# Attention rows and router logits from one matmul group, and another order of the first loads

**Profiler page.** The page is one execution under the profiler, slowest core; times in us unless marked ns, Lnnn a source line. Parts: engine busy times, 40 slices in busy tenths (PEclk is TensorE's granted clock), DMA queues, the critical chain, the costliest instruction groups (busy, mean ns, idle before and its releaser), DMA issues.

```text
span 363.0 us, 6930 instructions
## 1 busy us (share of the span) xinstructions
PE 349.9 (96%) x2628; PEld 315.2 (87%) x2628; DVE 231.5 (64%) x507; ACT 175.8 (48%) x299; POOL 72.6 (20%) x65
## 2 busy tenths in 40 slices
PE   6998999979999999999999999999999889999997
PEld 6887888869998989989899898898988677999986
DVE  6667888875574571854737638267181499988920
ACT  1334464422264572845627446455361789757422
POOL 4328588875000000000000000000020480000000
PEclk9999999967999999999999999999999999999999
DMA  7999997436309369385594764937331341101112
GB/s 217 420 420 414 412 410 266 173 130 225 112 7 343 123 242 326 119 281 181 199 346 123 262 226 141 353 125 253 112 87 45 106 133 41 60 29 58 60 43 102
DMA packets 30762, 70.11 MB, mean 193 GB/s; under 512 B 2320, under 2 KB 2832, under 8 KB 30224
## 3 DMA queue, kind: packets, MB, share of 16 engines
q1 hardware_dynamic: 26192, 59.25, 45.3%
q0 software_dynamic: 1920, 6.29, 5.3%
q10 hardware_dynamic: 2624, 4.22, 3.1%
HBM read 55.08 MB, written 14.68 MB: 192 GB/s over the span
## 4 chain that ended last, share of the span: by engine, by line
PE 84%; DMA 6%; ACT 3%; DVE 3%; issue 1%; POOL 1%; ACTq 0%; SPq 0%; POOLq 0%; DVEq 0%
PE bank L1161 79%; DMA qkv_sb<-qkv 6%; DVE w_raw L1104 2%; PE bank L1319 2%; PE bank L1219 2%; PE bank L1422 1%; POOL k_scaled L469 1%; PE bank L1236 1%; ACT w_raw L722 1%; ACT gate L720 1%; ACT x_all L730 1%; ACT w_sp L706 0%; PE bank L1366 0%; POOL q_scaled L464 0%; ACT w_raw L735 0%
## 5 line engine op out<-in xcount | busy, mean ns | idle before, releaser
L1161 PE MATMUL bank<-w_sp,h_sp 128*128 128x512 f32 (+1 forms) x480 | 107.3, 381 | 0.0
L1161 PEld LDWEIGHTS bank<-w_sp,h_sp 128*128 128x128 f32 x480 | 86.4, 188 | 16.7
L1161 PE MATMUL bank<-x_sp,w_sp 128*128 128x256 f32 x768 | 93.8, 283 | 0.1
L1161 PEld LDWEIGHTS bank<-x_sp,w_sp 128*128 128x128 f32 x768 | 93.1, 192 | 0.8 <-issue 0.3
L931 DVE TENSOR_TENSOR w_sp<-w_raw,w_sp 128x1024 fp32r<-128x1024 f32 x60 | 70.8, 1223 | 12.5 <-ACT w_sp L583 12.2
L583 ACT ACTIVATE w_sp<-w_raw 128x1024 fp32r<-128x1024 f32 x68 | 68.6, 1057 | 13.7 <-PE bank L1161 13.7
L1008 DVE SCALAR_TENSOR_TENSOR h_sp<-bank,h_sp 128x512 fp32r<-128x512 f32 x32 | 22.1, 690 | 62.9 <-ACT h_sp L623 61.9
L623 ACT ACTIVATE h_sp<-bank 128x512 fp32r<-128x512 f32 x32 | 19.1, 598 | 47.3 <-PE bank L1161 47.3
L1161 PE MATMUL bank<-w_sp 128*128 128x384 f32 x192 | 35.5, 338 | 3.0 <-ACT w_sp L706 1.5
L529 POOL DMA_INDIRECT x_all<-y_slots,early_u x3 | 3.1, 1049 | 172.7 <-DMA y_slots<-y_out 172.1
L1161 PEld LDWEIGHTS bank<-w_sp 128*128 128x128 f32 x192 | 33.3, 188 | 4.8 <-issue 2.1
(11 more groups left out here) (140 smaller groups left out, 403.1 us busy)
## 6 DMA issues: line engine op xcount, KB each, us to landing
w_raw<-w SPq DMA_DIRECT2D x32, 1024.0 KB, 5.5
qkv_sb<-qkv SPq DMA_DIRECT2D x22, 512.0 KB, 11.4
x_slots<-zeros SPq DMA_DIRECT2D x4, 1024.0 KB, 15.3
x_in<-x_slots SPq DMA_DIRECT2D x7, 512.0 KB, 7.0
y_slots<-y_out ACTq DMA_DIRECT2D x7, 512.0 KB, 5.7
out<-x_in SPq DMA_DIRECT2D x11, 256.0 KB, 2.0
w_raw<-w_val SPq DMA_DIRECT2D x1, 1024.0 KB, 5.3
w_raw<-w_out SPq DMA_DIRECT2D x1, 1024.0 KB, 7.1
```

What stands on the lines that cost most here:

```text
L1161: return nc.tensor.matmul(o, lhsT, rhs, start=start, stop=stop, skip_group_check=free)
```

**Starting point.**

| | before |
|---|---|
| time, median of 3 runs | 364.39 us (363.52 to 365.85) |
| profiled execution | 364.89 us, its span 363.0 us |
| TensorE busy | 349.9 us (96%) |
| VectorE busy | 231.5 us (64%) |
| ScalarE busy | 175.8 us (48%) |
| GpSimd busy | 72.6 us (20%) |
| mean granted TensorE clock of the span | 0.986 |
| HBM traffic | 55.08 MB read, 14.68 MB written |

**Task.**

```python
# 1. decayed linear attention, 2 batches x 8 heads x 768 positions x 64 channels
# 2. top-1 mixture of experts on its rows (1536 tokens x 512, 8 experts, F = 1024)
logits = np.einsum('bsd,de->bse', x, w_gate)
local_gate = 1.0 / (1.0 + np.exp(-np.einsum('bsd,de->bse', x, w_local).squeeze(-1)))
for b in range(B):
    prev_e = -1
    for s in range(S):
        fresh_e = int(np.argmax(logits[b, s]))
        if s == 0 or local_gate[b, s] < 0.5:
            e = fresh_e
        else:
            e = prev_e if prev_e >= 0 else fresh_e
        prev_e = e
        ls = logits[b, s] - logits[b, s].max()
        p = np.exp(ls)
        p /= p.sum() + 1e-09
        h = np.maximum(x[b, s] @ w1[e], 0.0)
        out[b, s] = p[e] * (h @ w2[e])
# 3. gate = sigmoid(causal 5-tap convolution of x); out = (gate * (x @ w_val)) @ w_out
```

**Patch.** The four transposes and the four 9-column matmuls of a tile become four matmuls whose moving operand is the identity with the router's columns beside it (128 + 9 columns). Each contraction block's logits are then a partial sum of its own, which a new VectorE reduction, `sum_logits`, adds up; only after it does ScalarE copy the rows. Tiles 2 and 3 are loaded ahead of the zero fill; two quarters of the fill go out behind tile 3 and two behind tile 4. GpSimd's first scatter moves one step later.

```diff
         def transpose_x / logits          (PE)
-                for d in range(DT):
-                    last = nc.tensor.transpose(ps_x[:, d * P:(d + 1) * P], xT[:, t % 2, d, :], ident[:, :])
-                last.then_inc(x_ok, 1)
-
-            def logits(t):
-                pe.wait_ge(xT_kept, t + 1)
...
-                for d in range(DT):
-                    last = mm(ps_logit[:, 0:E + 1], xT[:, t % 2, d, :], w_rt[:, d, :], d == 0, d == DT - 1)
-                last.then_inc(logit_ok, 1)
+            def rows_and_logits(t):
+                pe.wait_ge(xT_kept, t + 1)
+                if t == 0:
+                    pe.wait_ge(router_in, 16)
+                    pe.wait_ge(w_x_ok, 1)
+                if t:
+                    pe.wait_ge(x_kept, t)
+                for d in range(DT):
+                    last = mm(ps_x[:, d, 0:P + E + 1], xT[:, t % 2, d, :], w_x[:, d, :], d % 2 == 0, d % 2 == 1, True)
+                last.then_inc(x_ok, 1)
         the tile loop                     (PE)
                 if t >= 1:
-                    logits(t - 1)
+                    rows_and_logits(t - 1)
                 if t >= B:
                     between(t)
                 if t < KEPT:
                     keys_values(t)
-                if t >= 1:
-                    transpose_x(t - 1)
         keys_values                       (PE)
+                if t >= 2:
+                    pe.wait_ge(pick_ok, t - 1)
         VectorE
+            def sum_logits(t):
+
+                dve.wait_ge(x_ok, t + 1)
+                nc.vector.tensor_reduce(logit[:, t, :], ps_x[:, :, P:P + E + 1].rearrange("p d e -> p e d"), AX_X,
+                                        ALU.add).then_inc(logit_ok, 1)
...
-                nc.vector.max(top_v[:, q, :], ps_logit[:, 0:E])
-                link(nc.vector.tensor_copy(logit[:, t, :], ps_logit[:, 0:E + 1]))
-                nc.vector.tensor_scalar(fresh[:, q, :], ps_logit[:, E:E + 1], fresh_below[:, 0:1], None, ALU.is_lt)
+                nc.vector.max(top_v[:, q, :], logit[:, t, 0:E])
+                link(nc.vector.tensor_scalar(fresh[:, q, :], logit[:, t, E:E + 1], fresh_below[:, 0:1], None, ALU.is_lt))
...
+                if t >= 1:
+                    sum_logits(t - 1)
                 if t < KEPT:
                     add_state(t)
         ScalarE
+            nc.scalar.activation(w_x[:, :, 0:P], ident[:, :].unsqueeze(1).broadcast_to([P, DT, P]),
+                                 ACT.Copy).then_inc(w_x_ok, 1)
             def keep_x(t):
-                act.wait_ge(x_ok, t + 1)
+                act.wait_ge(logit_ok, t + 1)
         SyncE
             load_tile(0)
             load_tile(1)
+            load_tile(2)
+            load_tile(3)
...
+            sp.wait_ge(zeros_ok, 1)
+            sp.wait_ge(warm_ok, 1)
+            clear_slots(0)
+            clear_slots(1)
             for t in range(RING, TILES):
                 sp.wait_ge(xT_ok, t - RING + 1)
                 sp.wait_ge(scaled_ok, scaled_by(t - RING))
                 load_tile(t)
+                if t == RING:
+                    clear_slots(2)
+                    clear_slots(3)
         GpSimd
+                if t == 4:
+                    scatter(0)
-                if t >= 3:
+                if t >= 4:
                     scatter(t - 3)
```

More of the change, by code:

```diff
@@ L80, in moe_kernel @@
         no_add = sb("no_add", [P, P])
-        w_rt = sb("w_rt", [P, DT, E + 1])
+        w_x = sb("w_x", [P, DT, P + E + 1])
         conv_c = sb("conv_c", [P, DT, TAPS])
@@ L155, in moe_kernel @@
         prod1 = sb("prod1", [P, DT, SEQ])
-        bank = [ctx.enter_context(nc.psum_tensor(f"bank{i}", [P, 512], F32)) for i in range(8)]
+        bank = [ctx.enter_context(nc.psum_tensor(f"bank{i}", [P, 512], F32)) for i in (0, 1)]
+        two_banks = ctx.enter_context(nc.psum_tensor("bank2_3", [P, 1024], F32))
+        bank += [two_banks[:, 0:512], two_banks[:, 512:1024]]
+        bank += [ctx.enter_context(nc.psum_tensor(f"bank{i}", [P, 512], F32)) for i in range(4, 8)]
         ps_scores = [bank[0], bank[1]]
-        ps_x, ps_kv, ps_xT, ps_logit, ps_pick, ps_route = bank[2:8]
-        iota8_ps = ps_logit[:, 64:64 + E]
+        ps_x = two_banks[:, :].rearrange("p (d n) -> p d n", d=DT)
+        ps_kv, ps_xT, ps_pick, ps_route = bank[4:8]
+        iota8_ps = ps_kv[:, PAIRS * D:PAIRS * D + E]
+        ones8_ps = ps_kv[:, PAIRS * D + E:PAIRS * D + 2 * E]
         ones_ps = ps_pick[0:E, P:2 * P]
@@ L202, in moe_kernel @@
         xT_kept = sem("xT_kept")
+        w_x_ok = sem("w_x_ok")
         logit_ok = sem("logit_ok")
@@ L354, in _, with clear_slots @@
             load_tile(1)
-            sp.wait_ge(zeros_ok, 1)
-            sp.wait_ge(warm_ok, 1)
-            for n in range(SLOTS * DM // (P * UNIT)):
+            load_tile(2)
+            load_tile(3)
+            def clear_slots(n):
                 rows = SLOTS * P * UNIT // (SLOTS * DM)
@@ L361, in _ @@
                              zeros[:, :]).then_inc(slots_zero, 16)
-                if n < 2:
-                    load_tile(2 + n)
+            sp.wait_ge(zeros_ok, 1)
+            sp.wait_ge(warm_ok, 1)
+            clear_slots(0)
+            clear_slots(1)
             for t in range(RING, TILES):
@@ L555, in _ @@
         def _(act):
-            act.dma_start(w_rt[:, :, :], w_router).then_inc(router_in, 16)
+            act.dma_start(w_x[:, :, P:P + E + 1], w_router).then_inc(router_in, 16)
             act.dma_start(conv_c[:, :, :], conv_t).then_inc(conv_in, 16)
+            act.wait_ge(ident_ok, 2)
+            nc.scalar.activation(w_x[:, :, 0:P], ident[:, :].unsqueeze(1).broadcast_to([P, DT, P]),
+                                 ACT.Copy).then_inc(w_x_ok, 1)
             def keep_x(t):
-                act.wait_ge(x_ok, t + 1)
-                nc.scalar.activation(x_all[:, t, :], ps_x[:, :], ACT.Copy).then_inc(x_kept, 1)
+                act.wait_ge(logit_ok, t + 1)
+                nc.scalar.activation(x_all[:, t, :].rearrange("p (d n) -> p d n", d=DT), ps_x[:, :, 0:P],
+                                     ACT.Copy).then_inc(x_kept, 1)
             def keep_xT(t):
@@ L565, in keep_xT @@
                 if t >= 2:
-                    act.wait_ge(logit_ok, t - 1)
                     act.wait_ge(x_ok, t - 1)
@@ L837, in _ @@
             nc.vector.tensor_copy(iota8_ps, iota8[:, :])
+            nc.vector.memset(ones8_ps, 1.0)
             nc.vector.memset(ones_ps, 1.0)
@@ L869, in choose @@
                 dve.wait_ge(logit_ok, t + 1)
-                if t == B:
+                nc.vector.max(top_v[:, q, :], logit[:, t, 0:E])
+                link(nc.vector.tensor_scalar(fresh[:, q, :], logit[:, t, E:E + 1], fresh_below[:, 0:1], None, ALU.is_lt))
+                if t == B - 1:
                     nc.vector.memset(fresh_below[0:1, :], FRESH_BELOW)
-                nc.vector.max(top_v[:, q, :], ps_logit[:, 0:E])
-                link(nc.vector.tensor_copy(logit[:, t, :], ps_logit[:, 0:E + 1]))
-                nc.vector.tensor_scalar(fresh[:, q, :], ps_logit[:, E:E + 1], fresh_below[:, 0:1], None, ALU.is_lt)
                 link(nc.vector.max_index(top_i[:, q, :], top_v[:, q, :], logit[:, t, 0:E]))
@@ L880, in choose @@
                                         ALU.is_equal, ALU.mult)
-                nc.vector.tensor_scalar(pick[:, q, Q:Q + E], ps_logit[:, E:E + 1].broadcast_to([P, E]),
-                                        fresh_below[:, 0:1], None, ALU.is_ge).then_inc(pick_ok, 1)
+                nc.vector.tensor_scalar(pick[:, q, Q:Q + E], ones8_ps, fresh[:, q, :], None,
+                                        ALU.is_gt).then_inc(pick_ok, 1)
             def run_experts(t):
@@ L951, in _ @@
             run_experts(TILES - 2)
+            sum_logits(TILES - 1)
             choose(TILES - 1)
@@ L968, in _ @@
             dve.wait_ge(counts_ok, 1)
-            link(nc.vector.tensor_copy(counts[:, :], ps_logit[:, 0:E]))
+            link(nc.vector.tensor_copy(counts[:, :], ps_xT[:, 0:E]))
             link(nc.vector.tensor_tensor(levels[:, :, :], counts[:, :].unsqueeze(1).broadcast_to([P, OVER, E]),
@@ L1212, in within @@
                 last.then_inc(xT_ok, 1)
-            def transpose_x(t):
+            def rows_and_logits(t):
                 pe.wait_ge(xT_kept, t + 1)
+                if t == 0:
+                    pe.wait_ge(router_in, 16)
+                    pe.wait_ge(w_x_ok, 1)
                 if t:
@@ L1253, in late_rows @@
                     pe.wait_ge(x_kept, TILES)
-                    pe.wait_ge(state_ok, KEPT)
                 pe.wait_ge(slot_hot_ok, t - (TILES - LATE) + 1)
@@ L1289, in _ @@
             warm(3, bank[0])
-            logits(TILES - 1)
-            transpose_x(TILES - 1)
+            rows_and_logits(TILES - 1)
             route(TILES - 2)
@@ L1305, in _ @@
             pe.wait_ge(diag_ok, 1)
-            mm(ps_logit[:, 0:E], ones[0:E, :], counts_d[:, :], True, True).then_inc(counts_ok, 1)
```

(1 more changed line is left out.)

**Estimate beforehand.** TensorE was taken to bound the steady step before the change, VectorE after it. The terms -4.0 - 1.2 + 0.3 gave -4.9 us; with some lost to engines waiting for one another, 360.0 us was predicted, range 357.0 to 363.5.

**Effect.** New time over old: 0.9863, so faster.

The kernel with the change takes 359.55 us, median of 4 runs (358.74 to 361.01), beside 364.17 us (363.52 to 365.85, 4 runs) for the kernel before: 4.6 us less, ratio 0.9863 with a 95% interval of [0.9836, 0.9891]. The profiled execution took 361.01 us, span 359.2 us.

The account below looks back on a forecast made before the run.

Parts of the forecast that it names:

- the load order: Tile loads before 28 us: with tiles 2 and 3 first, tile 4 no longer queues behind all the fill, saving 1.2 us.
- the saving of the steps: Tile steps in the first 73 us: shorter steady steps counted over eleven steps, saving 4 us.
- engines that wait for one another: Whole sum: some of the -4.9 us is lost to engines now waiting for one another, hence 360.0 us.
- The saving of a step: TensorE in each tile step: the merged group takes about 1.1 us, saving 0.45 us a step.
- The pass of 137 columns: One of eight TensorE passes in the merged group: between 124 and 148 ns.
- the slow case: Merged pass over 250 ns, row copy and next group waiting for VectorE: step 6.3 us, time 369 us; slower given 0.06.
- VectorE takes over as the limit: Steady tile step: VectorE instead of TensorE bounds it, and it falls from 5.86 to about 5.5 us.
- VectorE's own need in a steady step: Steady tile step: about 5.3 us before; with a 0.3 us reduction gained and a 0.15 copy lost, 5.45 us.
- tile 5 as the cap: Tile loads: the bytes stay the same, so tile 5 lands no earlier and caps the load order's 1.2 us.
- 0.3 us back at the end of the stage: End of the tile stage: the extra reduction stands ahead of the last routing and costs about 0.3 us.

**Why the prediction was right.**

Measured: 4.6 us faster, where 4.4 us (360.0 us) had been forecast, within the range of 357.0 to 363.5 us. The mechanism was right in the main: TensorE's saving in each step, and the load order. That the sum came out within half a microsecond is in part luck: the saving of the steps was put 0.5 us too high and the load order 0.4 too low, 0.3 us was charged at the end of the stage and not seen there, and 0.5 us was taken off for engines that wait for one another.

**The main cause.** In the tile steps TensorE is the limit, and the merged group (rows and logits from four matmuls) takes 1.14 us of it where logits and transposes took 0.99 and 0.59: the steady step, from one tile's masked part to the next, goes from 5.86 to 5.43 us. With the merged group alone the kernel took 362.14 us, 2.5 less than the kernel before; with the load order alone 362.57 us, 2.0 less. The load order adds to that in two ways: it takes away waits of its own (tile 2 and tile 4), and it lets the merge keep what it saves before tile 4. Starts in one profile of each kernel, in us:

| start of | before | merge alone | load order alone | both |
|---|---|---|---|---|
| masked part, tile 0 | 9.69 | 10.36 | 9.67 | 10.27 |
| masked part, tile 4 | 33.13 | 33.07 | 31.56 | 30.38 |
| masked part, tile 11 | 72.94 | 69.89 | 71.37 | 67.90 |
| first matmul of the experts | 91.17 | 87.88 | 88.36 | 85.96 |
| median time | 364.17, 364.60 | 362.14 | 362.57 | 359.55 |

At tile 11 the merge alone is 3.05 us ahead, the load order alone 1.57, both 5.04, 0.4 more than the sum. At tile 4 the merge alone is 0.06 us ahead, since TensorE then waits 2.30 us for that tile's load instead of 0.85: it comes earlier and the load lands 0.5 us later.

**The saving of a step, forecast 0.45 us of TensorE: right.** It is 0.43. The pass of 137 columns, put between 124 and 148 ns, took 142; the slow case, over 250 ns, didn't come. The Trainium skill, "Perfetto Trace Analysis", section Transposes, advises to do a logical transpose as a transpose and not as a matmul. The transposes were indeed cheaper by themselves here (four passes, 0.59 us, against eight passes, 1.14 us), but the same stationary operand had to be loaded for the logits' eight passes anyway, at 124 ns for 9 columns, so 128 more columns cost 18 ns a pass. The weight loads took 0.97 us for the logits alone and 1.00 us for the merged group.

**"VectorE takes over as the limit: a steady step falls to 5.5 us": wrong step, small in its effect.** The failed term is VectorE's own need in a steady step, forecast 5.45 us. With one more VectorE operation in each step, VectorE ran without a wait at 5.50 us a step; that operation costs it 0.35 us (the last two steps, where VectorE doesn't wait, went from 4.82 to 5.17 us with it), so its own need is about 5.15 us. The steady step stayed at 5.43 us even with that operation. Part of the error is the reduction, put at 0.3 us: it shows as 0.19 us, overlaps its neighbours and adds 0.10 to the chain of the step. The rest the runs don't split. Only in the last two steps, where TensorE's work falls to 4.87 and 4.82 us, does VectorE need as much: its masks are 4.82 us apart in the last one, without a wait.

**"Over eleven steps I count 4 us": too much by half a microsecond.** Between the load order alone and both, the gain at tile 11 is 3.47 us. Eleven steps at the measured 0.43 us would have given 4.7; 0.6 of it is lost before the first step, since every kernel with the merged group starts its tile 0 0.6 to 0.7 us late (the last section), and 0.7 at tile 5.

**The load order, 1.2 us, and tile 5 as the cap: right, a little low.** Alone it was worth 1.57 us at tile 11; the wait for tile 4 accounts for 1.2 of it, and 0.4 at tile 2 was overlooked. Tile 5 does cap it: it landed at 31.94 us and made its step 6.13 us long, 0.7 more than the steady one. With the last 2 MB of the fill moved behind it, its scaling started at 26.32 us and that step too was 5.43 us.

**"0.3 us back at the end of the stage": not seen.** From the masked part of tile 11 to the first expert matmul the kernel took 18.23 us before and 18.06 after. The reduction is on the chain there (0.20 us at the last tile), but TensorE also ran that stretch differently: before, its granted clock was 0.50, the 1.2 GHz level, from 77 to 85 us, and every matmul on the chain was slow; after, it stayed at 1.00 until about 80 us, VectorE's routing chain set the pace, and the low clock followed from there to 84. Over the six profiles this stretch varied from 17.0 to 18.2 us, so a cost of 0.3 us can be neither shown nor ruled out.

**Behind it the gain is passed on whole, but for the clock.** The experts start 5.21 us earlier, and the span is 3.8 us shorter. The 1.4 us between them lie at the first projection behind the experts. From the first expert matmul to the end of the span four of the six kernels take 271.83 to 271.92 us; the profiled execution of the changed kernel, the slowest of its four, takes 273.24 us, and the kernel with the last half of the zero fill behind tile 5 273.09. The two lines of the stretch, first of the changed kernel, then of the kernel with the merged group alone (width, busy us of PE, PEld, DVE, ACT, POOL, clock, DMA share, GB/s):

```profile
280.96:291.96 11.00, 9.29 (x50) 9.28 (x51) 10.54 (x21) 7.90 (x19) 9.17 (x7) 0.84 0.60 169
```

```profile
282.88:293.88 11.00, 9.48 (x59) 9.47 (x60) 10.52 (x21) 9.38 (x22) 9.17 (x7) 1.00 0.58 169
```

Mean granted clock 0.84 against 1.00, and the same 36 matmuls of the projection take 7.80 us against 6.51: that is 1.3 of the 1.4 us. In the slow profile they begin at a granted clock of 0.50, the 1.2 GHz level, which holds for more than 2 us (0.50 from 282.67 to 285 us, 0.76 in the next microsecond, then 1.00). TensorE had been idle for 2.99 us before the slow ones, for 2.80 before the fast ones, and for 2.74 in the other slow profile, so the length of the pause alone doesn't decide. Whether the executions of the changed kernel that took 358.74 and 359.14 us are those without it stays open: they have no profile.

**What to carry to other kernels.**

Where a transpose and a thin matmul read the same stationary operand and TensorE is the limit, try the identity and the thin weights side by side: here the thin matmul had paid for the weight loads already. A saving ahead of a wait for a load was worth nothing here until the load moved too, so look at which tile's landing stands on the chain after the change and what is queued ahead of it. Before calling an engine the next limit, take what it needs from the distance between the starts of its operations where it doesn't wait, since short ones overlap: a reduction of 0.19 us added 0.10.

**What the runs showed of the hardware.**

Loading the router's weights into a wider tile (nine columns at a stride of 137, so four short pieces in each partition instead of one) raised the packets of its queue in the first 12 us from 288 to 672 and the load's time to landing from 2.8 to 6.5 us, for the same 18 KB. The queue also carries a 10 KB load of the convolution's weights in either kernel. The chain's first load, of tile 0, took 6.79 to 6.92 us in the four kernels with the wider tile and 6.21 in the kernel before; with the load order alone TensorE got that tile as early as before (first matmul on it at 6.63 us against 6.70), so the order isn't the reason. The stretches of the kernel before from 8 to 28 us, in which the zero fill and the loads ran together, moved 406 to 428 GB/s. The Trainium skill's page "DMA: Bandwidth & Descriptors" gives 435 GB/s as the fabric's ceiling (section Specifications), and the trace lies just under it. So bytes queued ahead of a tile delay it by their own time: for 2 MB that is some 5 us at 410 GB/s, an estimate, and with them moved behind tile 5 that tile was there at least 5.6 us earlier (31.94 us against before 26.32). These two views, of the kernel before and of the changed one, show the load and its queue from 0 to 12 us (KB, median us to landing; packets, MB, share):

```profile
q10 hardware_dynamic: 288, 0.03, 2.1%
...
w_rt<-w_router ACTq DMA_DIRECT2D x1, 18.0 KB, 2.8
```

```profile
q10 hardware_dynamic: 672, 0.03, 3.8%
...
w_x<-w_router ACTq DMA_DIRECT2D x1, 18.0 KB, 6.5
```

That the packets are what delays tile 0 is argued from their timing; loading the weights in one piece and copying them into place was not tried.
